# Where the empty steps of a routed expert stage stand: at the end of the tile tables, or at every seventh step

### Which function is being tuned?

```python
def reference(...):
    a = attn(q, k, v, mem_k, mem_v)          # 4 x 8 heads, 768 x 64, chunks of 32 queries, 8 memory keys
    x = a.transpose(0, 2, 1, 3).reshape(3072, 512)
    x = moe(x)
    h = np.maximum(np.maximum(x @ w1, x @ w2), x @ w3)   # 512 -> 768
    return h @ w_out                                     # 768 -> 512

def moe(x):                                  # 8 experts, 512 -> 1024 -> 512
    noisy = x @ w_gate + np.log1p(np.exp(x @ w_noise)) * noise
    top2 = the two largest of each row; w = softmax over these two
    for e in range(8):
        for k in range(2):
            mask = top2[:, k] == e
            out[mask] += w[mask, k, None] * (np.maximum(x[mask] @ w1[e], 0) @ w2[e])
    return out
```

### What was edited?

The router's tables are laid out so that an empty step can stand only at steps 6, 13, 20, 27, 34, 41 and 48, the first of these first; a slot, a start and an end of an expert behind such a step are shifted by the number of empty steps ahead (max(0, (tile + 6 * 56 - 7 * tiles) * 43 >> 8)). TensorE asks in these seven steps alone whether the tile is real, in a loop of three rounds of 14 steps and a straight rest. ScalarE stores a result in every step, empty or not. In each step ScalarE casts x first and VectorE subtracts x first, ahead of the hidden layer's work. The counts of stores and the weights of the rows are worked out ahead of VectorE's loop, and no longer behind it. GpSimd gathers the first four tiles' rows in a row and weighs none; VectorE weighs all of them, after it has split one weight chunk. The 28 filling transpositions between the first two x2 transpositions are gone. New buffers and semaphores that are gone are left out here.

```diff
@@ -57,7 +57,8 @@
 MID = N // 2
 K_AT = ({1: (0, 1), 2: (2,), 3: (3,)}, {0: (0,), 1: (1,), 2: (2,), 3: (3,)})
 XG = U // 3
-SURE = TOPK * U // 2 * 2
+GAP = 7
+SURE = (TOPK * U - 3) // 2 * 2
...
@@ -572,36 +575,25 @@
 
 
             pool.wait_ge(y_filled, 16)
-            pool.wait_ge(r_stores, 4)
-            pool.wait_ge(wt_ready, 1)
-
-            def stored(counts, lowest):
-                for j in range(2):
-                    n = pool.value_load(counts[0:1, j:j + 1], min_val=lowest, max_val=16 * (T // 2 + 1))
-                    pool.wait_ge(y_stored[j], n)
-                    apart()
-
-            stored(nfirst_i, 16 * (NE // 2 - 1))
+            pool.wait_ge(r_stores, 1)
+            for j in range(2):
+                n = pool.value_load(nfirst_i[0:1, 1 - j:2 - j], min_val=16 * (NE // 2 - 1), max_val=16 * (T // 2 + 1))
+                pool.wait_ge(y_stored[j], n)
+                apart()
+
             def gather_first_rows(u):
                 for k, dst in enumerate((ga_first[u], gb_first[u])):
                     pool.indirect_dma_start(out=dst, out_offset=None, in_=y_dram,
                                             in_offset=bass.IndirectOffsetOnAxis(ap=slot_i[:, k, u:u + 1], axis=0)
                                             ).then_inc((g_landed + g_first)[u], 16)
 
-            gather_first_rows(0)
-            gather_first_rows(1)
-            a, b = ga_first[0], gb_first[0]
-            pool.wait_ge(g_landed[0], 32)
-            pool.tensor_scalar(b, b, wt[:, 1, 0:1], None, ALU.mult).then_inc(ab_weighed, 1)
-            pool.tensor_scalar(a, a, wt[:, 0, 0:1], None, ALU.mult).then_inc(ab_weighed, 1)
-            pool.wait_ge(ab_weighed, 2)
-            pool.tensor_tensor(a, a, b, ALU.add).then_inc(x2_first, 1)
-            gather_first_rows(2)
-            gather_first_rows(3)
+            for u in range(GT):
+                gather_first_rows(u)
             for j in range(2):
                 pool.wait_ge(xT_landed[j], 16 * ((T + 1 - j) // 2))
             pool.wait_ge(xTL_ready, T)
-            stored(nstored_i, 16 * (NE // 2))
+            for j in range(2):
+                pool.wait_ge(y_stored[j], 16 * ((T + 1 - j) // 2))
 
             def gather2(u, r, j):
                 pool.wait_ge(g_landed[j], 32 * r)
@@ -707,13 +699,6 @@
                 act.wait_ge(y_ready, t + 1)
                 act.dma_start(y_dram[bass.ds(t * P, P), :], ys[j][:]).then_inc(y_stored[j], 16)
 
-            def y_out_if_any(t, r, j):
-
-                with act.If(ntiles > t):
-                    y_out(t, r, j)
-                with act.Else():
-                    act.sem_inc(y_ready, 1)
-
             def xTH_copy(t, j, first=False):
                 act.wait_ge(x_joined, t + 1)
                 if not first:
@@ -756,31 +741,30 @@
             act.activation(hTH[0][:], hc[:], ACT.Relu).then_inc(hTH_ready, 1)
             high_due(1)
             for j in range(2):
+                xTH_copy(3 + j, 1 - j)
                 first_planes(2 + j, j)
                 hTH_relu(1 + j, 1 - j)
-                xTH_copy(3 + j, 1 - j)
                 high_due(2 + j)
                 y_out(j, 0, j, True)
 
             with act.Fori(0, (SURE - 2) // 2) as i:
                 for j in range(2):
                     t = 2 * i + 2 + j
+                    xTH_copy(t + 3, 1 - j)
                     first_planes(t + 2, j)
                     hTH_relu(t + 1, 1 - j)
-                    xTH_copy(t + 3, 1 - j)
                     high_due(t + 2)
                     y_out(t, i + 1, j)
             act.wait_ge(y_filled, 16)
-            ntiles = act.value_load(ntiles_i[0:1, 0:1], min_val=NE, max_val=T)
             for t in range(SURE, T):
+                if t + 3 < T:
+                    xTH_copy(t + 3, (t + 1) % 2)
                 if t + 2 < T:
                     first_planes(t + 2, t % 2)
                 if t + 1 < T:
                     hTH_relu(t + 1, (t + 1) % 2)
-                if t + 3 < T:
-                    xTH_copy(t + 3, (t + 1) % 2)
                 high_due(t + 2)
-                y_out_if_any(t, t // 2, t % 2)
+                y_out(t, t // 2, t % 2)
 
 
             def x2TH_copy(g, n, j, first=False):
...
@@ -958,17 +942,21 @@
             step(dve.tensor_tensor_scan(small[:, 1], seg[:, 0, 1:1 + NE], small[:, 0], 0.0, ALU.mult, ALU.add))
             tend = small[:, 1]
             step(tt(small[:, 2], tend, small[:, 0], ALU.subtract))
+            to_gap = small[:, 6, 0:1]
+            step(ts(to_gap, small[:, 1, NE - 1:NE], -float(GAP), float((GAP - 1) * (T + 1)), ALU.mult, ALU.add))
             step(tt(R[12][:], inc[:], BACK, ALU.add))
             step(stt(out=R[0][:], in0=small[:, 2].unsqueeze(2).to_broadcast([P, NE, U]), scalar=float(P),
                      in1=R[12][:], op0=ALU.mult, op1=ALU.add))
             step(tt(ohs[:], oh[:], R[0][:].unsqueeze(1).to_broadcast([P, TOPK, NE, U]), ALU.mult))
             step(dve.tensor_reduce(slot_f[:], ohs[:].rearrange("p k e u -> p k u e"), axis=AX.X, op=ALU.add))
-            step(dve.tensor_copy(slot_i[:], slot_f[:]))
-            step(ts(col_i[:], slot_i[:], 7, None, ALU.arith_shift_right))
+            step(dve.tensor_copy(slot_l[:], slot_f[:]))
+            step(ts(col_i[:], slot_l[:], 7, None, ALU.arith_shift_right))
             KU = TOPK * U
             cflat = "p k u -> p (k u)"
-            dve.tensor_copy(col_b[:], col_i[:].rearrange(cflat))
             step(dve.tensor_copy(col_f[:], col_i[:]))
+            step(ts(shift_i[:, 0], col_f[:].rearrange(cflat), to_gap, 43.0, ALU.add, ALU.mult))
+            step(ts(shift_i[:, 1], shift_i[:, 0], 8, None, ALU.arith_shift_right))
+            stt(out=col_b[:], in0=shift_i[:, 1], scalar=0.0, in1=col_f[:].rearrange(cflat), op0=ALU.max, op1=ALU.add)
             step(stt(out=row_b[:], in0=col_f[:].rearrange(cflat), scalar=-float(P), in1=slot_f[:].rearrange(cflat),
                      op0=ALU.mult, op1=ALU.add))
             dve.wait_ge(const_step, 10)
@@ -988,9 +976,16 @@
             low_first(2)
             step(ts(first_i[:, 0], inc[:, :, GT - 1], float(P - 1), None, ALU.add))
 
+            step(ts(slot_s[:].rearrange(cflat), shift_i[:, 1], 0.0, float(P), ALU.max, ALU.mult))
+            step(tt(slot_i[:], slot_s[:], slot_f[:], ALU.add))
             dve.wait_ge(r_table, 1)
             ts(tokidx[:], G_ps[:, 0:T], float(MID), None, ALU.add).then_inc(r_done, 1)
-            tstart = small[:, 2]
+            step(ts(small[:, 3], tend, -1.0, None, ALU.add))
+            step(ts(small_i[:, 0:2], small[:, 2:4], to_gap, 43.0, ALU.add, ALU.mult))
+            step(ts(ends_i, small_i[:, 0:2], 8, None, ALU.arith_shift_right))
+            step(stt(out=small[:, 4:6], in0=ends_i, scalar=0.0, in1=small[:, 2:4], op0=ALU.max, op1=ALU.add))
+            step(ts(small[:, 7], small[:, 5], 1.0, None, ALU.add))
+            tstart, tend = small[:, 4], small[:, 7]
 
             def all_tiles(row):
                 return row.unsqueeze(1).to_broadcast([P, T, NE])
@@ -1022,7 +1017,7 @@
             step(dve.tensor_copy(pieces_i[:, 1:], et[:]))
             step(dve.memset(free_i[:], 1))
             step(dve.tensor_copy(ntiles_i[:], small[:, 1, NE - 1:NE]))
-            ts(free_i[:, 1:, EP // 2:], small[:, 1, 0:NE - 1].unsqueeze(2).to_broadcast([P, NE - 1, EP // 2]), 1.0,
+            ts(free_i[:, 1:, EP // 2:], tend[:, 0:NE - 1].unsqueeze(2).to_broadcast([P, NE - 1, EP // 2]), 1.0,
                None, ALU.add).then_inc(r_tiles, 1)
 
 
@@ -1069,32 +1064,35 @@
             h_join(1)
             step(ts(first_i[:, 1], first_i[:, 0], 7, None, ALU.arith_shift_right))
             step(ts(small[:, 3], first_i[:, 1], 0.0, None, ALU.max))
-            step(tt(small[:, 4], small[:, 3], tstart, ALU.add))
-            step(dve.tensor_reduce(small[:, 5, 0:1], small[:, 4], axis=AX.X, op=ALU.max))
-            with dve.Fori(0, (T - 5) // 2) as i:
-                for j in range(2):
-                    t = 2 * i + j
-                    second_planes(t + 2, j)
-                    hT_low(t + 1, 1 - j)
-                    xT_low(t + 3, 1 - j)
-                    x_join(t + 4, i + 2, j)
-                    h_join(t + 2)
-            for r, (count, to) in enumerate(((small[:, 5, 0:1], nfirst_i), (ntiles_i[:], nstored_i))):
-                for j in range(2):
-                    pair = pairs_i[:, 2 * r + j]
-                    step(ts(pair[:, 0:1], count, float(1 - j), None, ALU.add))
-                    step(ts(pair[:, 1:2], pair[:, 0:1], 1, None, ALU.arith_shift_right))
-                    ts(to[:, j:j + 1], pair[:, 1:2], 4, None, ALU.logical_shift_left).then_inc(r_stores, 1)
+            step(tt(small[:, 3], small[:, 3], small[:, 2], ALU.add))
+            step(dve.tensor_reduce(small[:, 5, 0:1], small[:, 3], axis=AX.X, op=ALU.max))
+
+            step(ts(small[:, 5, 1:2], small[:, 5, 0:1], to_gap, -1.0, ALU.add, ALU.add))
+            step(ts(small_i[:, 0, 0:1], small[:, 5, 1:2], 43.0, None, ALU.mult))
```

(81 more changed lines are left out.)

### Where does the old version spend its time?

How to read it: one execution, slowest core, us unless ns; L and a number is a source line. 1 busy time by engine, 2 the same in 40 slices (tenths; PEclk the granted TensorE clock), 3 DMA queues, 4 the chain that set the end, 5 groups by cost and what they waited for, 6 DMA issues and landing times.

```text
span 1158.3 us, 22010 instructions
## 1 busy us (share of the span) xinstructions
PE 1114.6 (96%) x6635; PEld 931.1 (80%) x6636; DVE 586.6 (51%) x708; ACT 383.0 (33%) x533; POOL 411.5 (36%) x396
## 2 busy tenths in 40 slices
PE   7996989999999999999999999599999999999998
PEld 6885968888888888888888887588888888888887
DVE  5887866465664755746456474543522314141120
ACT  4776144344342433424434343211111112121111
POOL 5440166446362551643746365322110203010000
PEclk9998899999999999999999999799999999999999
DMA  9889468668577685775768878321111102110001
GB/s 339 280 278 381 137 160 206 170 164 204 157 204 175 155 219 120 195 199 138 191 163 207 179 180 203 93 73 54 55 55 37 55 37 55 55 37 24 13 10 64
DMA packets 217205, 165.72 MB, mean 143 GB/s; under 512 B 178528, under 2 KB 180192, under 8 KB 217120
## 3 DMA queue, kind: packets, MB, share of 16 engines
q1 hardware_dynamic: 191776, 89.45, 29.5%
q0 software_dynamic: 17744, 61.61, 19.7%
q10 hardware_dynamic: 7632, 13.90, 3.3%
HBM read 95.19 MB, written 28.31 MB: 107 GB/s over the span
## 4 chain that ended last, share of the span: by engine, by line
PE 90%; DMA 5%; DVE 2%; issue 1%; ACT 1%; SPq 1%; POOL 0%; DVEq 0%; POOLq 0%; ACTq 0%
PE A_ps L1307 9%; PE A_ps L1309 9%; PE A_ps L1308 9%; PE H_ps L1307 8%; PE H_ps L1309 8%; PE H_ps L1308 8%; PE Y_ps L1307 8%; PE Y_ps L1308 8%; PE Y_ps L1309 8%; DMA hTp<-hp 3%; PE O_ps L1229 2%; PE S_ps L1204 2%; PE X_ps L1309 1%; PE X_ps L1308 1%; PE C_ps L1309 1%; PE C_ps L1308 1%
## 5 line engine op out<-in xcount | busy, mean ns | idle before, releaser
L514 POOL TENSOR_TENSOR wL<-raw,wH 128x1024 f32 (+1 forms) x65 | 168.9, 2598 | 113.9 <-ACT wH L742 105.6
L1307 PE MATMUL A_ps<-x2TH,wH 128*128 128x512 f32 (+1 forms) x456 | 175.5, 385 | 2.9 <-DVE x2TL L1115 2.9
L1049 DVE COPY hc<-hTp 128x2048 uint16<-128x2048 uint16 x55 | 109.0, 1982 | 130.8 <-DMA hTp<-hp 130.8
L1307 PE MATMUL Y_ps<-wH,hTH 128*128 x424 | 166.2, 392 | 7.3 <-issue 5.6
L1308 PE MATMUL A_ps<-x2TL,wH 128*128 128x512 f32 (+1 forms) x456 | 173.2, 380 | 0.0
L1309 PE MATMUL A_ps<-x2TH,wL 128*128 128x512 f32 (+1 forms) x456 | 173.2, 380 | 0.0
L1307 PE MATMUL H_ps<-wH,xTH 128*128 (+1 forms) x424 | 166.5, 393 | 3.7 <-DVE xTL L1037 3.6
L1309 PE MATMUL H_ps<-wH,xTL 128*128 (+1 forms) x424 | 165.7, 391 | 0.0
L1308 PE MATMUL Y_ps<-wL,hTH 128*128 x424 | 165.7, 391 | 0.0
L1309 PE MATMUL Y_ps<-wH,hTL 128*128 x424 | 165.7, 391 | 0.0
L1308 PE MATMUL H_ps<-wL,xTH 128*128 (+1 forms) x424 | 165.6, 391 | 0.0
(11 more groups left out here) (216 smaller groups left out, 1610.6 us busy)
## 6 DMA issues: line engine op xcount, KB each, us to landing
raw<-weights POOLq DMA_DIRECT2D x66, 512.0 KB, 4.5
y_rows<-ys ACTq DMA_DIRECT2D x53, 256.0 KB, 2.4
vS<-vW SPq DMA_DIRECT2D x24, 520.0 KB, 4.3
qs<-qT SPq DMA_DIRECT2D x24, 256.0 KB, 5.3
out<-raw SPq DMA_DIRECT2D x24, 256.0 KB, 2.0
kB<-kW SPq DMA_DIRECT2D x12, 446.0 KB, 5.8
x_rows<-x_front SPq DMA_DIRECT2D x16, 256.0 KB, 7.5
raw<-weights SPq DMA_DIRECT2D x6, 512.0 KB, 6.3
```

Of the source, the lines that this page charges most:

```text
L514: pool.tensor_tensor(wL[:, bass.ds(at, CH)], src, wH[:, bass.ds(at, CH)].bitcast(F32), ALU.subtract).then_inc(w_split, 1)
L1049: dve.tensor_copy(hc[:].bitcast(U16).rearrange("p k (c two) -> p two k c", two=2), hTp[:].rearrange("p (two k) c -> p two k c", two=2)).th ...
L1307: mm(out_, xH, wH_, start=first, stop=False)
```

### How long did it take before?

| | before |
|---|---|
| median of 3 runs | 1158.7 us |
| profiled execution: its time, its span | 1159.86 us, 1158.3 us |
| PE busy | 1114.6 us (96%) |
| PEld busy | 931.1 us (80%) |
| DVE, ACT, POOL busy | 586.6, 383.0, 411.5 us |
| stores of tile results (y_rows<-ys) | 53 |
| mean granted TensorE clock | 0.982 of full speed |
| chain that ended last | PE 90%, DMA 5%, DVE 2% |

### What was predicted before the run?

TensorE is never idle for long through the expert stage, so only its ends and empty steps matter. Savings of some 14 us, less 2 for the router and 2 for inner empty steps and branches, gave 1148 us, range 1142 to 1155.

### What happened to the run time?

The kernel now needs 0.58% more time.

| | before | changed |
|---|---|---|
| median | 1159.5 us (8 runs, 1155.6 to 1167.8) | 1167.5 us (8 runs, 1164.0 to 1169.6) |
| ratio, 95% interval | 1 | 1.0058 (1.0032 to 1.0083) |
| profiled execution: its time, its span | 1159.86, 1158.3 us | 1165.69, 1163.9 us |
| stores of tile results | 53 | 55 |
| instruction packets (q8) in all | 40 | 67 |

The account below looks back on a forecast made before the run.

Parts of the forecast that it names:

- the long loop's branches: TensorE's long loop in the expert stage: its branches add 1 to 2 us, within plus 2 together with the inner empty steps.
- adverse case: Inner empty steps use up slack; late transpositions, weight loads and branches cost TensorE 8 us twice, router 2: 1163 us; slower 0.04.
- the end: Last second product's end to the next stage's start: 13.9 us falls to about 3.5, minus 10.5.
- The router: Added small VectorE steps, four ahead of the one-hots and five ahead of the first x join: plus 2 us.
- The last real tile: Before the last second product: integer work ahead of the loop cuts idle time 2 to 3 us; clock about 1 back.
- The empty steps inside: Empty steps at 41 and 48 let TensorE run ahead; hidden-layer chain has some 8 us slack: 0 to 1 each.

### Why was the prediction wrong?

The prediction was 1148 us (1142 to 1155), faster with a chance of 0.83. The changed kernel took 1167.5 us after 1159.5.

**The step that failed: the loop.** The prediction gave "the long loop's branches 1 to 2" us. The long loop cost 11.3: with TensorE's loop written out in full and nothing else changed, the kernel took 1156.2 us (ratio to before 0.9962, 0.9932 to 0.9991). The reverse edit agrees: the kernel before, with only its loop of 2-step bodies made into one of 14-step bodies, took 1168.6 us (1.0079, 1.0047 to 1.011), 9.4 us more than as it was. The long loop body is the main cause of the outcome. The change needed a body of 14 steps so that the seven special steps fall at fixed places in it. The loop turns twice. At each turn TensorE stands still (4.23 and 2.82 us in the changed kernel, 2.57 and 2.12 in the kernel before with the long body), and the product behind it runs at the lower of the two clock levels (1.2 GHz) for a while: its matmuls stand 0.43 us apart at 337 us where 0.23 is usual, and it takes 7.74 or 7.15 us instead of 5.44. The short body of before turned some 16 times between 240 and 600 us (360 us at 21.8 us a round) without an instruction packet and without a stop. The prediction's adverse case had TensorE lose 8 us twice, by late transpositions and weight loads at the empty steps and by the branches of a long body together; its sum did not hold this.

How large a body is can be read from the DMA queue that carries instructions, in the changed kernel with its loop written out: 19 packets with 0.31 MB in the 360 us that hold some 33 steps, 9.4 KB a step. By this estimate two steps are about 19 KB and 14 steps about 0.13 MB. The Trainium skill, "Runtime: NRT & Kernel Launch", section on instruction fetch mechanics, says that instructions arrive in blocks of 16 KiB ahead of execution, and that a taken branch to a target outside the current window "forces a DMA fetch of the target page before execution can continue". By that rule the traces agree in three points: packets average 16.5 KB (0.38 MB in 23), between 240 and 600 us the stops come at the loop's head alone, and within 20 us around each turn there are three packets where the written-out kernel has one. Not every point is shown: in the kernel before with the long body no packet falls into the stops themselves.

**The right step: the end.** The prediction said that two empty tiles behind the last real one make VectorE go through the DMA transposition before it can weigh, and that moving them saves 10.5 us between the last second product and the last stage. It went from 13.97 to 3.26 us, 10.7 saved. With the empty steps put back at the end, VectorE weighing all rows and the loop written out, TensorE waited 16.65 us at that place, and the stretch took 20.8 us where the same kernel with the inner empty steps took 3.25. But the gain there is not the kernel's: TensorE comes to that place 8.4 us earlier than before when no empty step stands inside (725.96 after 734.39), and the whole layout was worth 2.0 us by the medians (1158.2 and 1156.2), with intervals that overlap.

**The router.** Forecast plus 2 for the added small VectorE steps. They all stand behind the products that rank the tokens; from these to the first expert product it is 27.02 us after 26.40, plus 0.6 (26.98 to 27.38 in the three changed kernels with the loop written out).

**The last real tile.** Forecast 2 to 3 us less idle time before its second product, and about 1 from the clock. Idle time and slow clock at the end of the stage came to 7.9 us before (5.79 and a product of 7.58 instead of 5.44) and to 6.3 in the changed kernel (22.58 us for the last three products instead of 16.32): 1.7 less. With the loop written out the last second product had 1.12 us of idle time before it and the full clock (5.57 us).

**The empty steps inside: mis-sized.** The prediction gave each 0 to 1 us, from some 8 us of slack in the hidden-layer chain. In the changed kernel the first (41) did cost 0.4 us; around and behind the second (48), only seven steps later, 7.7 us were lost in stops and in the slower products behind them (2.07 and 2.10 at 660 us, 0.79 at 687, 2.59 at 722, small ones beside). With the empty steps at the end there was no stop in this part. The slack was read rightly: from the end of VectorE's subtraction for a tile to its second product the kernel before has 7.8 to 8.6 us in all steps but the ends. It was taken as if it were there for both, though TensorE gains a whole step, 10.9 us, on the other engines at each empty one. In the changed kernel it falls to 2.9 to 5.4 us around the first empty step and is 0.2 just ahead of the second. With the empty steps at 21 and 48 it came back to 8.2 within some 14 steps, and the kernel took 1150.0 us (four runs) against 1156.2. The direction is measured; how much of it is regained slack stays open, as half of the difference between the two traces stands around waits ahead of the first empty step, and the stop before the last tile's first product (2.30 us in the changed kernel, 3.17 with the loop written out) was no shorter (3.61).

Together, against the forecast: some 10 us too little for the loop, some 7 for the inner empty steps and 2 for the last tile, less 1.4 for the router. That is 17 to 18 of the 19.5 us between 1148 and 1167.5. The rest is not located: these terms are from the two profiled executions, which differ by 5.6 us where the medians differ by 8. Without the long loop the change makes the kernel faster by 3 us; with the empty steps spread as well, by tables that are fixed for 53 tiles, by 9.

### What carries over to other kernels?

Ask of every change of control flow how long the loop body becomes, in instructions, before asking what it computes: on an engine that is always busy a turn of a 14-step body cost 4 to 6.7 us, clock included, and one of a 2-step body nothing that could be seen; a program written out cost nothing there either. A wait that is removed at the end of a stage is a gain only if the work before it does not grow: count what TensorE loses upstream before booking it. An empty step that costs the busiest engine nothing still passes through all the others; at the end of a stage it delays the next stage, in the middle it eats lead, so keep empty steps apart from each other (here the lead took some 14 steps to come back). Check a wait that the profile puts down to one engine against what the waiter needed: when the data had been there for steps and the wait stands at a loop's head, test the jump: write the loop out.

### What did the runs show of the hardware that was not expected?

- Instruction fetches went unnoticed in a straight program (19 packets in 360 us, no stop between 240 and 580 us). At the backward jump over 14 steps TensorE stood still for 2.1 to 4.2 us.
- The queue line "q8 instruction" went with the length of the loop body: no line from 240 to 600 us with the 2-step body, 22 and 23 packets with the 14-step body, 19 written out.
- A stop of 2 to 3 us can bring the clock down for the next product, but need not. Behind a stop of 2.82 us the granted clock was 0.91 over 20 us and the product took 7.15 us instead of 5.44; this is 1.7 of the 4.0 to 4.7 us of such a turn. Behind stops of 2.08 us (at 226 us, loop written out) and 3.08 us (before the last second product, kernel before with the long body) the product ran at the full clock, 5.54 and 5.57 us.
